# Attention scores over 64 rows for every tile, with the first two tiles reordered

**Trace summary.** The page is one execution under the profiler, slowest core; times in us unless marked ns, Lnnn a source line. Parts: engine busy times, 40 slices in busy tenths (PEclk is TensorE's granted clock), DMA queues, the critical chain, the costliest instruction groups (busy, mean ns, idle before and its releaser), DMA issues.

```text
span 556.3 us, 10240 instructions
## 1 busy us (share of the span) xinstructions
PE 523.1 (94%) x3481; PEld 460.9 (83%) x3481; DVE 437.4 (79%) x949; ACT 294.8 (53%) x649; POOL 101.2 (18%) x189
## 2 busy tenths in 40 slices
PE   2685999999999999999999999999999999999997
PEld 1574888888778788877899999999999999999996
DVE  4679878887889897877879766867877787786666
ACT  4768766788787678767656442412422332141221
POOL 4501022041302222243424030030012003000000
PEclk9978899999999999999999999999999999999999
DMA  8888233485434254001030101021021001100013
GB/s 198 229 208 215 71 108 95 121 238 142 119 121 123 82 168 126 20 1 39 0 115 1 48 30 38 1 77 39 1 75 38 0 12 63 38 0 2 29 50 148
DMA packets 23779, 44.93 MB, mean 81 GB/s; under 512 B 2876, under 2 KB 9032, under 8 KB 23736
## 3 DMA queue, kind: packets, MB, share of 16 engines
q1 hardware_dynamic: 23424, 44.38, 27.6%
q10 hardware_dynamic: 312, 0.01, 0.0%
HBM read 39.13 MB, written 5.24 MB: 80 GB/s over the span
## 4 chain that ended last, share of the span: by engine, by line
PE 72%; DVE 16%; ACT 6%; issue 4%; POOL 1%; DMA 1%; ACTq 0%; DVEq 0%; SPq 0%
PE hidden L473 9%; PE hidden L474 8%; PE hidden L475 8%; PE scores_b L475 3%; PE scores_a L475 3%; PE scores_b L474 3%; PE scores_a L474 3%; PE scores_a L473 3%; PE scores_b L473 3%; PE turned L473 3%; PE turned L474 3%; PE turned L475 3%; PE mixed L1600 2%; PE y_acc L473 2%; PE y_acc L475 2%
## 5 line engine op out<-in xcount | busy, mean ns | idle before, releaser
L872 ACT ACTIVATE acts<-gate 128x512 fp32r<-128x512 f32 x36 | 22.8, 632 | 118.1 <-DVE gate L1368 111.0
L474 PE MATMUL hidden<-down_lo,acts 128*128 128x512 f32 x144 | 56.6, 393 | 0.0
L475 PE MATMUL hidden<-down_hi,acts 128*128 128x512 f32 x144 | 56.5, 392 | 0.0
L473 PE MATMUL hidden<-down_hi,acts 128*128 128x512 f32 x144 | 56.3, 391 | 0.0
L1385 DVE TENSOR_TENSOR out_acc<-hidden,out_acc 128x512 f32<-128x512 f32 x60 | 41.4, 690 | 12.2 <-PE hidden L475 10.5
L760 ACT ACTIVATE probs_t<-turned 116x512 f32<-116x512 f32 x48 | 28.6, 596 | 38.3 <-PE turned L1585 38.2
L473 PE MATMUL hidden<-in_hi,xt_hi 128*128 128x512 f32 x96 | 43.6, 454 | 5.3 <-DVE xt_lo L1205 4.3
L750 ACT ACTIVATE probs<-logits,neg_max 128x232 f32<-128x232 f32 x96 | 45.8, 483 | 1.1 <-DVE neg_max L1182 1.1
L740 ACT ACTIVATE qk_hi<-qk_raw 128x720 fp32r<-128x720 f32 x48 | 38.4, 801 | 9.2 <-PE scores_b L1573 4.9
L473 PE MATMUL scores_a<-yt_hi,w_hi 128*128 128x256 f32 x144 | 40.9, 284 | 0.0
L473 PE MATMUL turned<-yt_hi,w_hi 128*128 128x256 f32 x144 | 40.8, 284 | 0.0
(11 more groups left out here) (180 smaller groups left out, 1567.2 us busy)
## 6 DMA issues: line engine op xcount, KB each, us to landing
qk_raw<-qk_pairs SPq DMA_DIRECT2D x96, 180.0 KB, 3.2
v_in<-v_windows SPq DMA_DIRECT2D x12, 448.0 KB
w_raw<-w_gate SPq DMA_DIRECT2D x6, 512.0 KB, 3.7
w_raw<-w_val SPq DMA_DIRECT2D x6, 512.0 KB, 4.6
down_raw<-w_down SPq DMA_DIRECT2D x6, 512.0 KB, 3.6
out<-out_acc SPq DMA_DIRECT2D x12, 256.0 KB, 2.0
staging<-w_in SPq DMA_DIRECT2D x4, 512.0 KB, 8.1
staging<-w_out SPq DMA_DIRECT2D x4, 512.0 KB, 7.1
```

What stands on the lines that cost most here:

```text
L473: pe.matmul(acc, hi, other_hi, start=first, stop=False)
L474: pe.matmul(acc, hi, other_lo, start=False, stop=False)
L475: return pe.matmul(acc, lo, other_hi, start=False, stop=last)
L872: nc.scalar.activation(act_hi[:, half].rearrange("p f n -> p (f n)"), gate[:, half], ACT.Copy).then_inc(act_rounded, 1)
```

**Timings so far.**

| what | value |
|---|---|
| time, median of 3 (lowest to highest) | 557.28 us (556.91 to 557.29) |
| profiled execution: time / span | 558.4 us / 556.3 us |
| busy over the span | PE 94%, DVE 79%, ACT 53%, POOL 18% |
| PE busy in the first 60 us | 37.4 us |
| chain that ended last | PE 72%, DVE 16%, ACT 6%, issue 4% |
| DMA packets | 23779, 44.93 MB |
| loads of `qk_raw` | 96 of 180.0 KB, 3.2 us from issue to landing |

**Reference program.**

```python
def reference(q, k, v, n_global, n_local, ...):
    scores = q @ k.T / sqrt(64)                      # each head
    is_local = (rel >= 0) & (rel < n_local)          # rel = query - key; n_local 96
    keep = is_global | is_local                      # the first n_global = 8 keys
    scores = where(keep, scores - slope * dist, -1e9)
    a = exp(scores - max(scores)); a = a / (sum(a) + 1e-9)
    x = concat_heads(a @ v)                          # 1536 x 512

    h = x @ w_in                                     # 1536 x 1024
    e = exp(h - max(h)); solu = h * e / (sum(e) + 1e-9)
    y = (solu - mean) / sqrt(var + 1e-6) * g_ln @ w_out

    yn = y / sqrt(mean(y * y) + 1e-6) * rms_g
    return (silu(yn @ w_gate) * (yn @ w_val)) @ w_out2
```

**Modification.** With `COMPACT = 12` every tile is of the new kind. The first head's queries and keys of a pair go to partitions 0 to 63 and the second head's to 64 to 127, 360 columns in all, each loaded once by two transfers a half. Rounding and subtraction take all 128 partitions of 360 columns. A head's scores are four products of parts over its 64 rows, the two heads' products alternating. In the first two turns the order of rounding, splitting, SoLU products and loads is another, and each pair's logits wait for its own biases.

```diff
--- before.py
+++ after.py
@@ -421,18 +421,27 @@
 
 
 
-        round_1 = {(-1, 1): [(0, 0)], (-1, 3): [(0, 1)], (0, 0): [(1, 0), (1, 1)],
-                   (0, 2): [(2, 0)], (0, 3): [(2, 1)], (1, 0): [(3, 0)], (1, 1): [(3, 1)]}
-        split_1 = {divmod(pairs * t + p + 1, pairs): halves for (t, p), halves in round_1.items()}
-
+        round_1 = {(-1, 1): [(0, 0)], (0, 0): [(1, 0), (1, 1)],
+                   (0, 1): [(2, 0)], (0, 3): [(2, 1)], (1, 0): [(3, 0)], (1, 1): [(3, 1)]}
+        split_1 = {(0, 0): [(0, 1)], (0, 1): [(1, 0), (1, 1)], (0, 2): [(2, 0)],
+                   (1, 0): [(2, 1)], (1, 1): [(3, 0)], (1, 2): [(3, 1)]}
+
+        COMPACT = 12
         LEAD = 2
 
+        def is_compact(n):
+
+            return n < COMPACT * pairs
+
+        def qk_count(a):
+
+            return 64 * min(a + 1, COMPACT) + 32 * max(0, a + 1 - COMPACT)
+
         def next_split(t, p):
 
             n = pairs * (t + AHEAD) + p
-            if t < LEAD:
-                return n + 3
-            return None if (t, p) == (LEAD, 0) else n + 2
+            first = {(-1, 0): (2, 3), (-1, 3): (), (0, 0): (n + 2, n + 3), (LEAD, 0): ()}
+            return first.get((t, p), (n + 3,) if t < LEAD else (n + 2,))
 
         turn_at = {(5, 0): 0, (5, 1): 1, (6, 1): 2, (6, 2): 3, (9, 0): 4, (9, 1): 5, (10, 1): 6, (10, 2): 7}
         scale_y_at = {(5, 1): 0, (6, 3): 3, (9, 1): 4, (10, 3): 7}
@@ -488,7 +497,14 @@
                 if a >= 1:
                     sp.wait_ge(qk_split, n - pairs + 1)
                 for half in range(2):
-                    sp.dma_start(qk_raw[half * d:(half + 1) * d, p], qk_pairs[a, p]).then_inc(qk_loaded[p], 16)
+                    to = qk_raw[half * d:(half + 1) * d, p]
+                    if is_compact(n):
+                        for at, here in ((0, slice(half * WIN, (half + 1) * WIN)),
+                                         (WIN, slice(KEYS + half * P, KEYS + (half + 1) * P))):
+                            width = here.stop - here.start
+                            sp.dma_start(to[:, at:at + width], qk_pairs[a, p][:, here]).then_inc(qk_loaded[p], 16)
+                    else:
+                        sp.dma_start(to, qk_pairs[a, p]).then_inc(qk_loaded[p], 16)
 
             def load_v(a, even):
                 if a >= 2:
@@ -590,14 +606,15 @@
                     load_qk(1, 3)
                     load_block(sp, 1)
                     load_qk(2, 0)
+                    load_v(1, 1)
+                    load_qk(2, 1)
                     return
                 if t == 0:
                     finish_x(t, general)
-                    load_qk(2, 1)
-                    load_block(sp, 2)
-                    load_qk(2, 2)
-                    load_qk(2, 3)
-                    load_v(1, 1)
+                    for half in range(2):
+                        wait_split(sp, 0, half)
+                        load_half(sp, 2, half)
+                        load_qk(2, 2 + half)
                     load_v(2, even)
                     load_block(sp, 3)
                     return
@@ -734,10 +751,11 @@
             def round_qk(n, p):
                 if not is_pair(n):
                     return
-                act.wait_ge(qk_loaded[p], 32 * (n // pairs + 1))
+                act.wait_ge(qk_loaded[p], qk_count(n // pairs))
                 if n >= 2:
                     act.wait_ge(scores_ready, n - 1)
-                nc.scalar.activation(qk_hi[:, p % 2], qk_raw[:, p], ACT.Copy).then_inc(qk_rounded, 1)
+                cols = slice(0, WIN + P if is_compact(n) else QK)
+                nc.scalar.activation(qk_hi[:, p % 2, cols], qk_raw[:, p, cols], ACT.Copy).then_inc(qk_rounded, 1)
 
             def exp_pair(n, even, p):
                 if not is_pair(n):
@@ -894,14 +912,18 @@
                     n = pairs * a + p
                     if t == 0 and p == 0:
                         round_x(t, even)
+                        exp_pair(pairs, 1, 0)
+                        round_qk(n + 2, 2)
+                        round_block(act, 0, 1)
+                        round_qk(n + 3, 3)
                     if (t, p) in scale_y_at:
                         scale_y(scale_y_at[t, p])
                     if p < 3 and (t, p) in normalise_at:
                         normalise_y(normalise_at[t, p])
                     if p == 2 and is_tile(t - 1):
                         round_ln(t - 1, 0)
-                    if next_split(t, p) is not None:
-                        round_qk(next_split(t, p), next_split(t, p) % pairs)
+                    for ahead in next_split(t, p) if (t, p) not in ((-1, 0), (0, 0)) else ():
+                        round_qk(ahead, ahead % pairs)
                     if p == 3 and is_tile(t):
                         exp_hidden(t)
                     for place in round_y_at.get((t, p), ()):
@@ -915,7 +937,8 @@
                         round_x(t, even)
                     if p == 2 and is_tile(t - 1):
                         round_ln(t - 1, 1)
-                    exp_pair(n + 1, 1 - even if p < pairs - 1 else even, (p + 1) % pairs)
+                    if (t, p) != (-1, 3):
+                        exp_pair(n + 1, 1 - even if p < pairs - 1 else even, (p + 1) % pairs)
                     if p == 1 and is_tile(t - DRAIN):
                         copy_y(t - DRAIN, even)
                     if p == 3 and is_tile(a):
@@ -966,6 +989,7 @@
                 general_attention()
             round_qk(2, 2)
             exp_pair(0, 0, 0)
+            round_qk(3, 3)
             for t in range(-AHEAD, last):
                 one_tile(t, t % 2)
             round_x(last, last % 2)
@@ -1159,6 +1183,10 @@
                     return
                 dve.wait_ge(qk_rounded, n + 1)
                 hi = qk_hi[:, p % 2].bitcast(F32)
+                if is_compact(n):
+                    nc.vector.tensor_tensor(k_lo[:, p % 2, 0:WIN + P], qk_raw[:, p, 0:WIN + P], hi[:, 0:WIN + P],
+                                            ALU.subtract).then_inc(qk_split, 1)
+                    return
                 nc.vector.tensor_tensor(k_lo[:, p % 2], qk_raw[:, p, 0:KEYS], hi[:, 0:KEYS], ALU.subtract)
                 nc.vector.tensor_tensor(qk_hi[d:, p % 2, KEYS:], qk_raw[d:, p, KEYS:], hi[d:, KEYS:],
                                         ALU.subtract).then_inc(qk_split, 1)
@@ -1172,8 +1200,8 @@
                     dve.wait_ge(bias_first, 2)
                     if p > 0:
                         dve.wait_ge(bias_rest, 2 * p)
-                if n == pairs:
-                    dve.wait_ge(bias_others, heads)
+                elif n < 2 * pairs:
+                    dve.wait_ge(bias_others, 2 * p + 2)
                 for h in range(2):
                     if n >= 2:
                         dve.wait_ge(probs_ready, 2 * (n - 2) + h + 1)
@@ -1393,24 +1421,29 @@
                         normalise_x(t)
                     if p == 3 and is_tile(t):
                         max_hidden(t, 1)
-                    take_logits(n + 1, 1 - even if p < pairs - 1 else even, (p + 1) % pairs)
-                    if p == 3 and is_tile(a):
+                    if t < 0 and p == 3:
                         invert_sums(a, 1 - even)
                     if t == 0 and p == 0:
+                        split_block(dve, 0, 0)
+                        split_x(t, even)
+                    take_logits(n + 1, 1 - even if p < pairs - 1 else even, (p + 1) % pairs)
+                    if t >= 0 and p == 3 and is_tile(a):
+                        invert_sums(a, 1 - even)
+                    if t == 1 and p == 0:
                         split_x(t, even)
                     if p == 2 and is_tile(t - 1):
                         split_ln(t - 1, 0)
                     if p == 2 and is_tile(t):
                         max_hidden(t, 0)
-                    if t == -AHEAD and p == 0:
-                        split_qk(n + 2, 2)
-                    if next_split(t, p) is not None:
-                        split_qk(next_split(t, p), next_split(t, p) % pairs)
+                    for ahead in next_split(t, p):
+                        split_qk(ahead, ahead % pairs)
+                    if t == 1 and p == 0:
+                        measure_hidden(t - 1)
                     if p == 0 and is_tile(t - 1):
                         take_variance(t - 1)
                     if p == 1 and is_tile(t - 1):
                         apply_norm(t - 1)
-                    if p == 0 and is_tile(t) and not (t == 0):
+                    if p == 0 and t > 1:
                         split_x(t, even)
                     if p == 2 and is_tile(t - 1):
                         split_ln(t - 1, 1)
@@ -1418,7 +1451,8 @@
                         scale_of_y(scale_at[t, p])
                     if p == 3 and is_tile(t):
                         gate_hidden(t)
-                        measure_hidden(t)
+                        if t > 0:
+                            measure_hidden(t)
                     if t == -AHEAD and p == 0:
```

(19 more changed lines are left out.)

**Outcome.** The kernel now needs 2.2% more time.

The changed kernel takes 569.41 us (median of 4 runs, 567.61 to 570.52) against 557.12 us before: ratio 1.0218, 95% interval 1.0189 to 1.0246, so 12.3 us slower. The direction is the one that the forecast held likelier; the time lies 0.4 us above the upper end of its range, and the loss is four times the 3 us forecast.

What follows compares the result with a forecast made beforehand. TensorE was taken to set the time from about 60 us, with full DMA engines between 10 and 20 us. The sum was 557.3 - 8 - 2 + 13 = 560.3 us, range 547 to 569, slower at 0.56.

Steps and rivals of the forecast that it cites:

- in the first 60 us, with 16 pairs prepared and the loads reordered, I estimate 8 us: At the start, before TensorE is full: halved loads and shorter rounding and subtraction save an estimated 8 us.
- The rival that the two halves would run one after the other: In the scores on TensorE: four more products of 0.11 us a pair would add some 18 us; no chance given.
- the one that a change of rows costs nothing: On TensorE: changing rows does not empty the array, so only savings stay, about 547 us; no separate chance given.
- 13 us of changes of shape: Ten full-TensorE tiles: seven further changes each, 70 x 0.17 = 12 us, about 13 with the exposed first weight load.
- 2 us of waits that go: Where TensorE is full: lighter VectorE and ScalarE work buys only the small waits for VectorE, about 2 us in all.

**Why the prediction was right in direction and wrong in size.**

**The main cause** of the 12.3 us is the doubled number of loads on SyncE in the first 50 us, in the new order. Each half's load became two transfers, and SyncE took about 0.64 us for each, at 180 KB and at 58 and 32 KB alike: the first tile's sixteen took 10.4 us to issue where eight had taken 5.0. With the halves loaded by one transfer each (which lays out the input otherwise and makes the packets larger) and all else as changed, the kernel took 558.7 us: 10.7 us came back. That issuing and not the smaller packets is the limit is argued from the DMA engines' 0.61 and from SyncE's queue, which waited for others for 6 us of the first 50 where it had waited for 17.

**The failed step: "in the first 60 us, with 16 pairs prepared and the loads reordered, I estimate 8 us" of gain.** It read the full DMA engines as the limit at the start, and halved their bytes. The bytes of these loads did halve, but the engines were then only 0.61 busy between 10 and 20 us: the transfers were not handed out fast enough. ScalarE's waits for loads rose from 4.4 to 10.2 us, and the start came out 8.3 us late. The number of transfers stood in the diff, the 0.63 us apiece in the trace before (eight in 5.04 us), and the sum had no term for them. Without the doubled number the start gains 1.6 us in the profiled execution, a fifth of the estimate.

**Number and order act together.** Four transfers a pair in the old kernel cost 2 us, the whole new form in the old order 3.2 us, the new order with the old form 3.5 us. In the changed kernel SyncE issues six more transfers ahead of the release of the first x; x was ready at 28.5 us and was rounded at 32.9. With that release first, the time fell to 565.3 us: 4.1 us. That is still 5 us more than with the old order throughout (560.3 us); the other reordered turns and loads were not tried apart, so which of them costs this is open. The traces point to the rounding of the SoLU layer's weights, which in the new order comes 5 us later on ScalarE; the products that need it start 4.1 us later.

**The cost on TensorE was of the right kind and size.** Changing the array from 128 rows to 64 and back does cost time: 0.39 us around a pair's scores. The forecast was 0.17 to 0.19 us for each side. Over a turn's four pairs it comes to an estimated 1.3 us, so 12 us in nine turns, where the forecast had 12 to 13 in ten. The Trainium skill, "TensorEngine Tiling (Array Packing)", section Key Properties, says that changing the tiling mode drains TensorE and that tiles can execute in parallel; the trace fits both, with that 0.39 us and with two heads' products that start together. The rival that the two halves would run one after the other, for some 18 us, is out; so is the one that a change of rows costs nothing.

**What came back there was too small.** The sum had 13 us of changes of shape against 2 us of waits that go. In the nine full turns after the start, each of which takes one tile of 128 tokens through the SoLU layer and scores the next, TensorE was busy 8.1 us longer, and its idle time fell from 5.25 to 0.95 us: net 3.8 us. Against the estimated 12 us of changes of shape some 8 us came back, four times the sum's 2 us; the trace before already had 5.25 us of idle time there. That it comes from the shorter rounding and subtraction is argued: the waits that went were for VectorE, whose busy time fell from 150.07 to 131.08 us. Keeping the new form in the first three tiles alone gave 565.2 us, 4.2 us less than with all twelve, with the nine turns back at 175.8 us for 179.6. So the form itself costs 4 us where TensorE is full, not the sum's 11.

**The direction came right mostly by luck.** The forecast had the loss on TensorE and a gain at the start; two thirds of the measured loss lie at the start. The two errors, 16 us at the start (8 gained in the sum, 8.3 lost in the run) and 7 the other way in the full turns, partly cancelled: 3 us forecast, 12.3 measured.

**What to carry to other kernels.**

Count transfers as well as bytes: where one engine issues all loads, halving the bytes while doubling the number can turn a stage limited by bandwidth into one limited by issue, and then a sum over bytes has the wrong sign. Look for what else stands in the issuing engine's queue: a release behind six transfers waits for all of them. Where a change adds work on the full engine and takes some off the others, read the full engine's waits and idle time before: they are the room for what the others' relief can give back, here 5.25 us of idle time in nine turns where the sum had 2.

**What the runs showed of the hardware.**

- SyncE issued these loads about 0.64 us apart at either size: eight of 180 KB in 5.04 us, sixteen of 58 and 32 KB in 10.36 us. The Trainium skill, "DMA: Bandwidth & Descriptors", section "Issuing engines are not separate DMA queues", calls the time to initiate a transfer usually small relative to the transfer itself; the trace agrees for a single load, 0.64 us beside a median of 2.2 to 2.3 us from issue to landing. But the loads overlap and their issues do not, and so the issue set the pace at the start.
- Products over rows 0 to 63 and 64 to 127, into different banks, start within 0.01 us of each other (130.73 and 130.74 us), and eight stream in the time of four.
- Going to 64 rows left 0.17 us of idle weight load behind full-size transposes (37.61 us), as coming back from 64 columns did before (19.43 us). In the full turns, at a granted clock of 1.00, going to 64 rows and back between products of 512 columns took 0.39 us.
